# One group instead of two for the nine transposed blocks of an attention tile

### Which function is being tuned?

```python
q_pool = q.reshape(B, H, S // 2, 2, D).mean(axis=3)
scores = scale * (q_pool @ k.transpose(0, 1, 3, 2))
attn = exp(scores - max(scores)); attn = attn / (sum(attn) + 1e-09)
x = (attn @ v).transpose(0, 2, 1, 3).reshape(B * S, H * D)   # 1152 x 512
h = x @ w_in                                                 # 512 -> 2048
x = softplus(h) @ w_out                                      # 2048 -> 512
xn = x / sqrt(mean(x * x) + 1e-06) * rms_g
y = (silu(xn @ w_gate) * (xn @ w_val)) @ w_out2              # 512 -> 1536 -> 512
```

### What was edited?

The table of groups has one entry, blocks 0 to 9, in place of two, 0 to 4 and 4 to 9. Every loop over the groups (transposes, cast, subtraction) and every count of `t_full`, `t_hi` and `t_free` follows from it: a tile has one cast and one subtraction of 128 x 1152 elements. The PSUM buffer is the same three banks.

```diff
--- before.py
+++ after.py
@@ -21,7 +21,7 @@
 KB = S // P
 SC = 384
 NG = S // SC
-GROUPS = ((0, 4), (4, KB))
+GROUPS = ((0, KB),)
 PARTS = ((0, 2), (2, NT))
 CT = 384
 NC = B * Q // CT
```

### Where does the old version spend its time?

One profiled execution on the slowest core, in us unless ns is written; L12 is line 12 of the kernel. 1 busy time (PEld: TensorE's weight loads), 2 busy tenths in 40 slices (PEclk: granted clock), 3 DMA queues, 4 the chain that ended last, 5 costly groups with the idle time before them and its releaser, 6 DMA issues.

```text
span 673.6 us, 11153 instructions
## 1 busy us (share of the span) xinstructions
PE 666.0 (99%) x4168; PEld 658.3 (98%) x4168; DVE 434.1 (64%) x591; ACT 416.5 (62%) x747; POOL 434.5 (65%) x440
## 2 busy tenths in 40 slices
PE   8999999999999999999999999999999999999998
PEld 7999999999999999999999999999999999999998
DVE  5889999899999956413797156215992463137961
ACT  5788898888888966545454366345444465355441
POOL 6868686686858437666665766666666666666653
PEclk9999999999999999999999999999999999999999
DMA  5775457574545234443543554444444544434432
GB/s 144 176 169 133 106 124 173 125 163 106 124 115 125 78 106 126 122 133 101 147 128 98 155 170 129 135 126 120 130 126 126 173 125 126 126 109 141 126 105 83
DMA packets 43349, 86.75 MB, mean 129 GB/s; under 512 B 6688, under 2 KB 9312, under 8 KB 43296
## 3 DMA queue, kind: packets, MB, share of 16 engines
q1 hardware_dynamic: 40768, 83.32, 46.7%
q10 hardware_dynamic: 2528, 2.72, 1.2%
HBM read 74.78 MB, written 2.40 MB: 115 GB/s over the span
## 4 chain that ended last, share of the span: by engine, by line
PE 94%; POOL 2%; ACT 2%; DVE 1%; DMA 1%; issue 0%; ACTq 0%; POOLq 0%
PE ps L842 21%; PE ps L843 21%; PE ps L844 21%; PE ps L805 11%; PE ps L792 10%; PE ps L782 5%; PE ps L783 4%; ACT big_hi L463 1%; DMA q_raw<-in_qT 1%; ACT prob L467 1%; PE ps L776 1%; PE ps L778 1%; PE ps L777 1%; POOL w_lo L369 0%; POOL q_sum L338 0%
## 5 line engine op out<-in xcount | busy, mean ns | idle before, releaser
L432 POOL TENSOR_TENSOR w_lo<-k_raw,w_hi 128x512 fp32r<-128x512 f32 x204 | 268.1, 1322 | 160.3 <-ACT w_hi L457 160.1
L457 ACT CAST w_hi<-k_raw 128x512 fp32r<-128x512 f32 x204 | 125.2, 619 | 135.2 <-PE ps L844 122.9
L842 PE MATMUL ps<-xt_hi,w_hi 128*128 128x384 f32 x480 | 161.3, 336 | 0.0
L843 PE MATMUL ps<-xt_lo,w_hi 128*128 128x384 f32 x480 | 160.4, 334 | 0.0
L844 PE MATMUL ps<-xt_hi,w_lo 128*128 128x384 f32 x480 | 160.3, 334 | 0.0
L842 PE MATMUL ps<-big_hi,w_hi 128*128 128x384 f32 x336 | 113.3, 337 | 0.0
L844 PE MATMUL ps<-big_hi,w_lo 128*128 128x384 f32 x336 | 113.0, 336 | 0.0
L843 PE MATMUL ps<-big_lo,w_hi 128*128 128x384 f32 x336 | 113.0, 336 | 0.0
L463 ACT CAST big_hi<-ps 128x512 fp32r<-128x512 f32 (+1 forms) x144 | 88.7, 641 | 32.6 <-PE ps L792 31.6
L619 DVE TENSOR_SCALAR_CACHE_REDUCE prob<-ps 128x1152 f32<-128x1152 f32 x72 | 97.7, 1357 | 16.1 <-PE ps L783 12.2
L626 DVE TENSOR_TENSOR big_lo<-ps,big_hi 128x512 fp32r<-128x512 f32 (+1 forms) x144 | 102.1, 750 | 1.5 <-ACT big_hi L463 0.6
(11 more groups left out here) (73 smaller groups left out, 929.2 us busy)
## 6 DMA issues: line engine op xcount, KB each, us to landing
k_raw<-in_w_stream SPq DMA_DIRECT2D x204, 256.0 KB, 2.7
q_raw<-in_qT SPq DMA_DIRECT2D x30, 288.0 KB, 4.8
v_raw<-in_v SPq DMA_DIRECT2D x16, 288.0 KB, 5.2
k_raw<-in_kT SPq DMA_DIRECT2D x15, 288.0 KB, 4.3
kt<-w_hi SPq DMA_DIRECT2D x15, 288.0 KB, 3.2
kt<-w_lo SPq DMA_DIRECT2D x15, 288.0 KB, 4.2
out_x<-prob ACTq DMA_DIRECT2D x12, 192.0 KB, 3.6
inv_wide<-inv_rows SPq DMA_DIRECT2D x8, 144.0 KB, 4.1
```

Of the source, the lines that this page charges most:

```text
L432: g.tensor_tensor(w_lo[:, s, :], w_raw[:, s, :], w_hi[:, s, :].bitcast(F32), ALU.subtract).then_inc(w_ready.sem, 1)
L457: a.copy(w_hi[:, s, :], w_raw[:, s, :]).then_inc(whi_ok.sem, 1)
L842: mm(dst, wh, hi_of(k), start=first and n == 0, stop=False)
L843: mm(dst, wh, lo_of(k), start=False, stop=False)
```

### What were the times without the change?

| what | value |
|---|---|
| time, median of 3 | 675.53 us |
| profiled execution: time, span | 675.36 us, 673.6 us |
| PE busy (share of the span) | 666.0 us (99%) |
| DVE busy | 434.1 us (64%) |
| ACT busy | 416.5 us (62%) |
| POOL busy | 434.5 us (65%) |
| first and last start of a block transpose (L792) | 12.0 us, 240.6 us |
| PE, DVE, ACT busy from 100 to 200 us | 99.82 us, 91.56 us, 84.64 us |
| granted TensorE clock, whole span | 0.999 |

### Faster or slower?

The kernel now needs 7.2% more time.

The kernel after takes 724.87 us (median of 4 runs, 722.82 to 725.77) against 675.94 us (4 runs): 1.0724 times as long, 95% interval 1.0711 to 1.0737. The profiled execution's span is 724.0 us, against 673.6.

A forecast was written before the change was run, and what follows sets the result against it. TensorE was taken as the limit before, a strict transpose-cast-subtraction cycle through one PSUM buffer after: 71 attention steps growing about 0.68 us each add 48 us to 675.5, about 724 us, range 706 to 742.

The forecast's parts named there:

- The ring: Attention stage, one PSUM buffer: nine transposes, one cast, one subtraction, then the next tile's first transpose; 3.9 us a tile.
- 71 steps: Attention stage, one tile each: every step was to grow by about 0.68 us, 48 us in all.
- the start of the cast: ScalarE can start only after nine transposed blocks: 0.63 us plus five more at 0.12, so 1.23 us.
- the two handovers: Between engines within a tile's cycle: about 0.2 us together with the first weight load, an estimate.
- The straight line through the means at 512 and 640 columns: Slope used for 1152 columns: cast about 1.13 us instead of 1.28, subtraction about 1.32 instead of 1.50.
- The 3.22 us a tile of the kernel before: TensorE's average per tile in attention, first transpose at 12.0 us, last at 240.6, 71 steps.
- TensorE's other work: Attention stage: some 1.7 to 2.6 us a tile, said to fit under the 2.45 us of cast and subtraction.
- The saving: Fixed costs saved on VectorE and ScalarE: cast about 1.13 us instead of 1.28, subtraction about 1.32 instead of 1.50.
- The strongest way to the other side: Subtraction ends early enough for TensorE's other work to cover it; only saved fixed costs count: 674 us; no separate chance.
- One side remark: TensorE in the attention stage after the change: said to be idle for a fourth of it.
- A lower clock as the way to a larger loss: TensorE, partly idle in attention, might be granted a lower clock; no size given, little weight.

### Why was the prediction right?

The main cause of the 49 us (724.87 against 675.94) is that one group turns three engines' work on a tile into a closed ring through the only PSUM buffer for transposed blocks: nine transposes, one cast, one subtraction, and only then the next tile. The ring takes 3.87 us, where TensorE alone had needed 3.21 us a tile on average (227.89 us for 71 steps). 71 steps grew by 47.8 us in the traces, where the prediction had 48. Mechanism and number were both right; the terms below show where small errors cancelled.

- **The ring was forecast at 3.9 us and measured 3.87.** Its terms: 1.21 us to the start of the cast (forecast 1.23), cast 1.12 (1.13), subtraction 1.36 (1.32), the two handovers 0.04 + 0.14 (0.2 with the first weight load). The straight line through the means at 512 and 640 columns put the subtraction 0.04 us too low, and the other three terms, each 0.01 to 0.02 too high, made up for it. The 3.22 us a tile of the kernel before was read from the first block of the first tile to the last block of the last one; from first block to first block it is 3.21.
- **That TensorE's other work fits under the ring was right, though not as it was worked out.** The prediction set up to 2.6 us of work under the 2.45 us of cast and subtraction, where it doesn't fit. What counts is the whole slot: the longest that came back in every pair of heads before took 3.73 us, less than the ring's 3.87. With half of the products with the values left out of the kernel after, TensorE was busy for 73 of 100 us instead of 88, and every steady step stayed at 3.87 us; the kernel took 722.87 us.
- **Both halves of the change count.** With the cast alone made whole the kernel took 697.56 us, with the subtraction alone 696.64 us, against 676.33 for the kernel before beside them. Neither is free and neither is the whole. With two of each, but all nine blocks handed over and taken back at once, it took 697.91 us: late handovers are 21.6 us, and the overlap of the second cast with the first subtraction, which only whole instructions give up, is the other 27.0.
- **The saving was real and worth nothing.** The casts are busy for 7.9 us less (88.7 to 80.8) and the subtractions for 4.3 less (102.1 to 97.8), but both engines then wait for each other and for TensorE: 90.1 us before casts and 73.0 before subtractions. The strongest way to the other side, that the rest of TensorE's work covers the ring so that the time stays at 674 us, failed for the same reason: 3.87 us exceed 3.73.
- **One side remark was off.** The prediction had TensorE idle for a fourth of the stage; it was busy for 87.65 of 100 us, so idle for an eighth. The sum did not use it. By the forecast's own step, 3.9 us for 3.22 us of work, a sixth would have followed; the busy time itself is modelled and rose from 666.0 to 677.7 us for the same 4168 matmuls.
- **A lower clock as the way to a larger loss** did not show in the steady steps: the granted clock from 20 to 290 us was 1.00. Ahead of them it fell once, which cost about 1 us (last section).

The Trainium skill, Perfetto Trace Analysis, section "Optimizing Scalar/DVE Operations", says that grouping into larger operations can improve throughput "if the engine is saturated". This case lies outside that condition: neither engine was the one that is full (VectorE 91.56 and ScalarE 84.64 of 100 us before, beside TensorE's 99.82), and grouping gained nothing. No run here shows grouping on an engine that is full.

### What carries over to other kernels?

Splitting the work on a buffer in two is what lets producer and consumers overlap when there is only one buffer. Before merging such instructions, add up the whole ring from the buffer's first write to its next: if the sum of the whole instructions and handovers exceeds the bottleneck engine's work for the same tile, the difference is paid in every tile. Do it slot by slot where the work varies, for a slot longer than the ring keeps its length: with the subtraction alone made whole the ring was 3.44 us, so 71 steps of 0.23 us over the average of 3.21 would have cost 16 us, but slots of 3.5 and 3.7 us stayed as they were, and the kernel took 20.3 us more. A constant step that doesn't change with the work in the slot, with no engine full, is the mark of such a ring in a trace. No run here gave the blocks a second buffer.

### What did the runs show of the hardware?

The subtraction of 1152 fp32 columns from PSUM took 1358 ns, with 1357 to 1360 ns as the extremes of 72. The Trainium skill, VectorE: DVE Perf Modes, section on the TRN2 errata, gives (N + 151) / 0.96 ns for an fp32 tensor_tensor add; that is 1357 ns for 1152 columns, 691 for 512 and 824 for 640. The traces agree for this subtraction, with one operand in PSUM: 1358, and means of 687 and 814 ns in the kernel before.

In the profiled execution after, the load of the identity matrix that the transposes need landed 7.4 us after its issue (6.3 us before), and TensorE stood idle for 2.2 us ahead of the first transposes. Its granted clock then fell to half (1.2 GHz, the lower of its two levels) in the stretch from 13.5 to 16 us, and the first nine transposes took 2.15 us instead of 1.17 (columns: stretch, its length, busy time of PE, PEld, DVE, ACT and POOL, granted clock, DMA share, GB/s):

```profile
11.00:13.50 2.50, 0.36 (x3) 0.04 (x1) 1.37 (x2) 1.35 (x2) 2.33 (x3) 0.94 0.85 177
13.50:16.00 2.50, 2.45 (x11) 2.48 (x12) 0.00 (x0) 0.26 (x1) 2.25 (x4) 0.50 0.01 5
```

The first step of 4.85 us is the mark of it, about 1 us. The ring's waits on TensorE later on, up to 1.5 us each, were not followed by such a fall: the clock stays at 1.00 through them.

The length of one idle stretch does not tell when the clock falls. In the kernel with two casts and two subtractions but all nine blocks handed over at once, TensorE stood idle for 2.08 us at the same place, and the clock stayed at 1.00. In the kernel after with half of its products left out, a wait of 2.11 us for a subtraction near the end of attention was followed by a clock of 0.50 from 284 to 286 us; the nine transposes took 1.99 us there, and the step 4.69. With the cast alone made whole, the clock was at 0.50 from 20 to 22 us, after waits of 1.84, 0.98 and 0.60 us in the 8 us before. What decides it stays open.
